# Logits of the last tile turned round, a running maximum for tiles 12 to 16, and outer products beside the scores, in attention followed by two mixtures of experts

**Trace summary.** The page is one execution under the profiler, slowest core; times in us unless marked ns, Lnnn a source line. Parts: engine busy times, 40 slices in busy tenths (PEclk is TensorE's granted clock), DMA queues, the critical chain, the costliest instruction groups (busy, mean ns, idle before and its releaser), DMA issues.

```text
span 983.0 us, 25607 instructions
## 1 busy us (share of the span) xinstructions
PE 964.4 (98%) x9726; PEld 896.5 (91%) x9726; DVE 726.2 (74%) x2018; ACT 561.6 (57%) x1368; POOL 617.2 (63%) x564
## 2 busy tenths in 40 slices
PE   7999999999999999999999999999999999999998
PEld 4777664599999999999999999999999999999998
DVE  7777751788887678767876787778768876886775
ACT  5767531554666675547554755475557654665542
POOL 4545320053878497849784978497849784978443
PEclk9999999999999999999999999999999999999999
DMA  6778679602002200220022002200220022001111
GB/s 203 248 289 279 249 271 395 262 26 87 2 2 86 87 2 2 87 87 2 1 87 86 2 2 87 87 1 2 87 87 1 2 87 87 1 2 39 49 44 65
DMA packets 36904, 87.70 MB, mean 89 GB/s; under 512 B 2992, under 2 KB 2992, under 8 KB 36784
## 3 DMA queue, kind: packets, MB, share of 16 engines
q1 hardware_dynamic: 36784, 86.07, 24.2%
HBM read 81.35 MB, written 4.72 MB: 88 GB/s over the span
## 4 chain that ended last, share of the span: by engine, by line
PE 88%; DVE 6%; DMA 3%; issue 1%; ACT 1%; SPq 0%; DVEq 0%; ACTq 0%
PE bank L901 22%; PE bank L905 21%; PE bank L903 21%; PE bank L861 7%; PE bank L624 3%; PE bank L657 3%; PE bank L613 2%; PE bank L792 2%; PE bank L844 2%; DMA early_raw<-slot_w_in 1%; PE bank L661 1%; DVE acc L1476 1%; DMA q_ring<-q_tiles 1%; DVE s_sum L1404 1%; DVE s_sum L1392 1%
## 5 line engine op out<-in xcount | busy, mean ns | idle before, releaser
L541 POOL TENSOR_TENSOR s_split<-s_sum,s_split 128x512 fp32r<-128x512 f32 x288 | 367.2, 1295 | 190.5 <-ACT s_split L1045 187.7
L1476 DVE SCALAR_TENSOR_TENSOR acc<-bank,gate_now,acc 128x256 f32<-128x256 f32 x441 | 223.5, 518 | 147.3 <-PE bank L905 146.5
L1045 ACT ACTIVATE s_split<-s_sum 128x512 fp32r<-128x512 f32 x288 | 181.6, 632 | 253.6 <-DVE s_sum L1387 138.5
L901 PE MATMUL bank<-t_split,s_split 128*128 128x256 f32 x1008 | 281.0, 279 | 3.2 <-DVE acc L1476 3.0
L903 PE MATMUL bank<-t_split,s_split 128*128 128x256 f32 x1008 | 278.9, 277 | 0.0
L905 PE MATMUL bank<-t_split,s_split 128*128 128x256 f32 x1008 | 278.9, 277 | 0.0
L901 PEld LDWEIGHTS bank<-t_split,s_split 128*128 128x128 f32 x1008 | 189.2, 188 | 8.1 <-DVE acc L1476 4.2
L905 PEld LDWEIGHTS bank<-t_split,s_split 128*128 128x128 f32 x1008 | 189.7, 188 | 0.0
L903 PEld LDWEIGHTS bank<-t_split,s_split 128*128 128x128 f32 x1008 | 189.3, 188 | 0.0
L901 PE MATMUL bank<-t_split,a 128*128 128x256 f32 x576 | 161.0, 280 | 0.3 <-DVE acc L1470 0.3
L903 PE MATMUL bank<-t_split,a 128*128 128x256 f32 x576 | 159.7, 277 | 0.0
(11 more groups left out here) (214 smaller groups left out, 1987.6 us busy)
## 6 DMA issues: line engine op xcount, KB each, us to landing
raw<-big_w_in SPq DMA_DIRECT2D x15, 2048.0 KB, 8.5
slot_raw<-slot_w_in SPq DMA_DIRECT2D x14, 1024.0 KB, 6.1
mid_raw<-slot_w_in SPq DMA_DIRECT2D x8, 1024.0 KB, 10.4
early_raw<-slot_w_in SPq DMA_DIRECT2D x5, 1024.0 KB, 7.7
q_ring<-q_tiles SPq DMA_DIRECT2D x18, 256.0 KB, 5.6
k_ring<-k_tiles SPq DMA_DIRECT2D x18, 256.0 KB, 5.9
out_rows<-acc SPq DMA_DIRECT2D x18, 256.0 KB, 2.0
v_ring<-v_rows SPq DMA_DIRECT2D x17, 256.0 KB, 2.7
```

The costliest lines, as they stand in the source:

```text
L541: pool.tensor_tensor(s_split[:, i, 1, :, :], s_sum[:, i, :, :], s_split[:, i, 0, :, :].bitcast(F32), ALU.subtract)\
L901: pe.matmul(to, left[:, 0, f, :], t_place(parity, k, 0)[:, f, :], start=(f == 0 and k in FRESH), stop=False, skip_group_check=k not in FRESH)
L1045: act.activation(s_split[:, i, 0, :, :], s_sum[:, i, :, :], ACT.Copy).then_inc(s_hi_ready, 1)
L1476: done = dve.scalar_tensor_tensor(out=to, in0=got, scalar=gate, in1=to, op0=ALU.mult, op1=ALU.add)
```

**Old kernel.**

| what | value |
|---|---|
| device time, median of 3 runs | 983.01 us (982.91 to 984.29) |
| the profiled execution | 985.04 us, span of the trace 983.0 us |
| granted TensorE clock | 1.00 in the whole span |
| TensorE busy | 964.4 us (98%) |
| VectorE, ScalarE, GpSimd busy | 726.2, 561.6, 617.2 us |
| chain that ended last | TensorE 88%, VectorE 6%, DMA 3% |
| TensorE idle for a releaser in 12 to 134 us | 1.0 us, for a tile of q |
| in the chain after 134.19 us | last logits 1.05 us, maxima turned 0.36, spreading of the maximum 0.40, dispatch of six tiles 1.96, scaled sum 0.76, fold 1.08, warm products 0.67 + 0.64 + 0.64 + 0.53 |

**Computes.**

```python
def _attn_ref(q, k, v):                      # batch 4, heads 8, seq 576, head_dim 64
    scores = scale * np.matmul(q, k.transpose(0, 1, 3, 2))
    rel = pos[:, None] - pos[None, :]
    bias = slopes[:, None, None] * (-np.abs(rel))[None, :, :]
    mask = (rel >= 0) & (rel < 128)
    scores = np.where(mask, scores + bias[None], -1000000000.0)
    attn = exp(scores - scores.max(-1)); attn = attn / (attn.sum(-1) + 1e-09)
    return np.matmul(attn, v)

def _moe_ref(x, phi, w1, w2):                # x 2304 x 512, phi 512 x 32, 8 experts of 4 slots, F 1024
    logits = x @ phi
    d = np.exp(logits - logits.max(0, keepdims=True))
    d /= d.sum(0, keepdims=True) + 1e-09
    slot_input = (d.T @ x).reshape(E, S_per_e, D)
    for e in range(E):
        slot_out[e] = np.maximum(slot_input[e] @ w1[e], 0.0) @ w2[e]
    c = np.exp(logits - logits.max(1, keepdims=True))
    c /= c.sum(1, keepdims=True) + 1e-09
    return c @ slot_out

def reference(...):
    x = _attn_ref(...) as 2304 x 512
    x = _moe_ref(x, ...)
    return _moe2_ref(x, ...)                 # 8 experts over all tokens, gates by 8 rounds of row and column scaling
```

**Modification.** The diff does four things. The value products of step g - 3 are split: the outer ones of the first head pair go right behind the scores of step g (except in two steps), the outer ones of the second pair come last, and the inner ones stand between. Tile 16's logits are made in a step earlier through another bank, and a running maximum over tiles 0 to 16 is taken, turned and spread inside attention, so tiles 12 to 16 are shifted by that maximum. The last tile's logits are made turned round (slots on partitions, copied to four groups of partitions), their maximum is taken along the row, the exponential is taken there, transposed back, and multiplied straight into the slot inputs; the sums of the other tiles are rescaled by a factor in the fold. The plain logits of the last tile, needed for the combine weights, and the combine softmax are moved behind the first weight parts.

```diff
--- before.py
+++ after.py
...
-    FIRST_TILES = 3
...
-    COMB_FROM = 4
+    LOGITS_FROM = 1
+    COMB_FROM = 8
...
         def logits_tile_due(g):
-            return (g - 6) // 2 if g >= 6 and g % 2 == 0 and (g - 6) // 2 < TILES else None
+            return (g - 6) // 2 if g >= 6 and g % 2 == 0 and (g - 6) // 2 < TILES - 2 else None
         def fold_tile_due(g):
-            return (g - 7) // 2 if g >= 7 and g % 2 and (g - 7) // 2 < TILES - 1 else None
+            return (g - 7) // 2 if g >= 7 and g % 2 and (g - 7) // 2 < TILES - 2 else None
+        RUN_STEP = QUADS + 1
+        assert x_tile_due(RUN_STEP) == TILES - 2 and fold_tile_due(RUN_STEP) == TILES - 3
...
-            pool.wait_ge(soft_vec, 4)
+            pool.wait_ge(pv_ready, QUADS)
...
-            def pv_quad(g):
-                t, half = divmod(g, 2)
-                if half == 0:
+            def values(u, rows, hp, j):
+                h = 2 * hp + j
+                return v_ring[rows, u % V_RING, h * HD:(h + 1) * HD]
+            def pv_to(side, hp, j):
+                return bank[(6, 2)[side]][j * HD:(j + 1) * HD, hp * HALF:(hp + 1) * HALF]
+            def pv_weights(g, rows, p, at, j, side):
+                col = at + (j + side) % 2 * HALF
+                return probs_t[rows, g % PROBS_T_RING, p, col:col + HALF]
+            def pv_begin(g):
+                t = g // 2
+                if g % 2 == 0:
                     if t == 0:
                         pe.wait_ge(v_cleared, 1)
                         pe.wait_ge(v_loaded[0], 16)
@@ -636,32 +655,31 @@
                     if t:
                         pe.wait_ge(x_t_copied[0], t)
                         pe.wait_ge(x_t_copied[1], t)
...
-                for p in range(GROUP_PAIRS):
-                    pe.wait_ge(probs_t_copied[p], g + 1)
-                    for side in range(2):
...
+            def pv_outer(g, p):
+                t, hp = g // 2, GROUP_PAIRS * (g % 2) + p
+                pe.wait_ge(probs_t_copied[p], g + 1)
+                for j in range(2):
+                    if not first_key(t, 0):
+                        pe.matmul(pv_to(0, hp, j), values(t - 1, slice(HALF, P), hp, j), pv_weights(g, slice(HALF, P), p, P, j, 0),
+                                  start=(p == 0), stop=(p == 1))
+                    last = pe.matmul(pv_to(1, hp, j), values(t + 1, slice(0, HALF), hp, j), pv_weights(g, slice(0, HALF), p, P, j, 1),
+                                     start=(p == 0), stop=(p == 1))
+                if p == 1:
+                    last.then_inc(pv_ready, 1)
+            def pv_inner(g, p):
+                t, hp = g // 2, GROUP_PAIRS * (g % 2) + p
+                pe.wait_ge(probs_t_copied[p], g + 1)
+                for side in range(2):
+                    alone = side == 0 and first_key(t, 0) > 0
                     for j in range(2):
...
-                last.then_inc(pv_ready, 1)
+                        pe.matmul(pv_to(side, hp, j), values(t, slice(0, P), hp, j), pv_weights(g, slice(0, P), p, (2 * P, 0)[side], j, side),
+                                  start=(p == 1 or alone), stop=(p == 0 or alone))
             def transpose_x(t):
                 pe.wait_ge(x_t_copied[0], t + 1)
@@ -673,27 +691,33 @@
                     last = pe.transpose(bank[7][:, j * P:(j + 1) * P], x_t[:, j, :], ident[:, :])
                 last.then_inc(x_ready, 1)
-            def slot_parts_of(t):
-                pe.wait_ge(x_written, t + 1)
+            def slot_parts_of(t, to):
+                if t < TILES - 2:
+                    pe.wait_ge(x_written, t + 1)
+                else:
+                    pe.wait_ge(scores_read, GROUP_HEADS * QUADS)
                 for j in range(DT):
-                    last = pe.matmul(bank[7][j * SLOTS:(j + 1) * SLOTS, 0:P], phi_sb[:, j, :], x_t[:, j, :], start=True, stop=True)
+                    last = pe.matmul(to[j * SLOTS:(j + 1) * SLOTS, 0:P], phi_sb[:, j, :], x_t[:, j, :], start=True, stop=True)
                 last.then_inc(parts_ready, 1)
-            def fold_parts(t):
+            def fold_parts(t, to):
                 pe.wait_ge(parts_copied, t + 1)
-                pe.matmul(bank[7][:, P:P + SLOTS], slot_parts[:, :], fold[:, :], start=True, stop=True).then_inc(logits_ready, 1)
-            def last_logits(t):
-                pe.wait_ge(x_t_copied[0], t + 1)
-                pe.wait_ge(x_t_copied[1], t + 1)
-                pe.wait_ge(scores_read, GROUP_HEADS * QUADS)
+                pe.matmul(to[:, P:P + SLOTS], slot_parts[:, :], fold[:, :], start=True, stop=True).then_inc(logits_ready, 1)
+            def last_logits_turned():
+                pe.wait_ge(x_t_copied[0], TILES)
+                pe.wait_ge(x_t_copied[1], TILES)
                 for j in range(DT):
-                    last = pe.matmul(bank[0][:, 0:SLOTS], x_t[:, j, :], phi_sb[:, j, :],
-                                     start=(j == 0), stop=(j == DT - 1))
+                    for a in range(GROUPS):
+                        last = pe.matmul(bank[3][a * SLOTS:(a + 1) * SLOTS, 0:P], phi_sb[:, j, :], x_t[:, j, :],
+                                         start=(j == 0), stop=(j == DT - 1))
+                last.then_inc(last_pe, 1)
+            def last_logits():
+                for j in range(DT):
+                    last = pe.matmul(bank[3][:, 0:SLOTS], x_t[:, j, :], phi_sb[:, j, :], start=(j == 0), stop=(j == DT - 1))
                 last.then_inc(logits_ready, 1)
@@ -704,8 +728,17 @@
                     pe.wait_ge(small_loaded, 32)
                 if g < QUADS:
                     score_quad(g)
+                if g == RUN_STEP + 1:
+                    pe.wait_ge(run_vec, 1)
+                    for a in range(GROUPS):
+                        last = pe.matmul(bank[1][a * SLOTS:(a + 1) * SLOTS, 0:P], run_stat[:, :], ident[:, :], start=True, stop=True)
+                    last.then_inc(run_pe, 1)
+                outer_first = 0 <= g - 3 < QUADS and g not in (SHARE_STEP, DISPATCH_STEP)
+                if outer_first:
+                    pv_begin(g - 3)
+                    pv_outer(g - 3, 0)
                 if fold_tile_due(g) is not None:
-                    fold_parts(fold_tile_due(g))
+                    fold_parts(fold_tile_due(g), bank[7])
                 if g == MAX_STEP:
                     pe.wait_ge(group_vec, 1)
                     pe.wait_ge(x_written, x_tile_due(g - 1) + 1)
@@ -725,20 +758,31 @@
                             .then_inc(x_used, 1)
                 if 0 <= g - 2 < QUADS:
                     transpose_quad(g - 2)
+                if g == RUN_STEP:
+                    slot_parts_of(TILES - 2, bank[0])
+                if g == RUN_STEP + 2:
+                    pe.wait_ge(run_vec, 2)
+                    pe.matmul(bank[1][:, P:P + SLOTS], ones[0:SLOTS, :], run_diag[:, :], start=True, stop=True).then_inc(run_pe, 1)
+                    last_logits_turned()
                 if x_tile_due(g) is not None:
-                    if x_tile_due(g) == TILES - 1:
-                        last_logits(TILES - 1)
                     transpose_x(x_tile_due(g))
+                if g == RUN_STEP:
+                    fold_parts(TILES - 2, bank[0])
                 if g == MAX_STEP:
                     pe.wait_ge(group_vec, 2)
-                if logits_tile_due(g) is not None and logits_tile_due(g) < TILES - 1:
-                    slot_parts_of(logits_tile_due(g))
+                if logits_tile_due(g) is not None:
+                    slot_parts_of(logits_tile_due(g), bank[7])
                 if g == SHARE_STEP:
                     pe.wait_ge(group_vec, 3)
                 if g == DISPATCH_STEP:
                     pe.wait_ge(group_stored, 1)
                 if 0 <= g - 3 < QUADS:
-                    pv_quad(g - 3)
+                    if not outer_first:
+                        pv_begin(g - 3)
+                        pv_outer(g - 3, 0)
+                    pv_inner(g - 3, 0)
+                    pv_inner(g - 3, 1)
+                    pv_outer(g - 3, 1)
...
-            warm(3)
-            pe.wait_ge(soft_vec, 1)
+            pe.wait_ge(run_act, 1)
+            for t in range(GROUP_TILES, TILES - 2):
+                rows = slice(t % GROUPS * SLOTS, (t % GROUPS + 1) * SLOTS)
+                pe.matmul(bank[4][rows, :], disp[:, t, :], x[:, t, :], start=True, stop=False).then_inc(x_used, 1)
+            pe.wait_ge(last_act, 1)
+            pe.matmul(bank[1][:, 2 * P:2 * P + SLOTS], last_disp_t, ident[0:SLOTS, 0:SLOTS], start=True, stop=True).then_inc(last_pe, 1)
+            pe.wait_ge(x_written, TILES - 1)
             for a in range(GROUPS):
-                last = pe.matmul(bank[6][a * SLOTS:(a + 1) * SLOTS, 0:P], stat_s[:, 0, :], ident[:, :], start=True, stop=True)
-            last.then_inc(soft_pe, 1)
-            warm(2)
-            pe.wait_ge(soft_vec, 2)
-            pe.matmul(bank[1][:, 0:SLOTS], ones[0:SLOTS, :], diag[:, :], start=True, stop=True).then_inc(soft_pe, 1)
-            warm(2)
```

(186 more changed lines are left out.)

**Estimate beforehand.** TensorE was taken to set the pace through attention, with the slot-weight queue taking over behind it. Gains of 3.7 + 2.3 - 0.7 = 5.3 us gave 977.7 us, range 973.5 to 982.0.

**Effect.** The edit hardly moved the run time (-0.17%).

The changed kernel takes 981.99 us (median of 20 executions, 980.21 to 984.21), the kernel before 983.53 us in the same comparison: a ratio of 0.9983, 95% interval 0.9977 to 0.9990, so 1.5 us less. The profiled execution took 982.08 us, its span is 980.0 us. The granted clock is 1.00 in it, the upper of its two levels (2.4 GHz).

The account below looks back on a forecast made before the run.

Parts of the forecast that it names:

- Step 1: Attention steps: outer products beside the scores remove one switch of 0.11 us in 34 of 36 steps, 3.7 us gained.
- counter-case: Attention: waiting for x_t ahead of the outer products stalls every second step 0.4 us, 7 us over 18 tiles, leaving 985 us.
- Step 2: End of attention: TensorE waits for x_t without scores ahead and for tile 16's folded logits, an estimated 1.5 us lost.
- Step 3: From attention's last copy of x_t to the first slot product: work leaves the path, 5.5 us instead of 9.3.
- Step 4: Slot-weight queue behind attention: its stream can start earlier, capped by idle time of 5 to 6 us; 0.7 us given back.

**Why the prediction was wrong.**

The prediction was 977.7 us, 5.3 us less than before, with 973.5 to 982.0 us as its range and 0.82 for faster. Measured were 981.99 us, 1.5 us less: just inside the range and on the forecast side, but under a third of the forecast size.

**The main cause.** Half of the outer products, moved right behind the scores, wait there for the copy of the previous tile's result (x_t), and in these steps the wait costs at least as much as the move gains. The prediction said of this wait that the copy "should just fit" behind the scores and put it at nothing; that is the step that failed. The move alone took the steps where no copy is due from 3.13 us down to 2.82, and those where one is from 3.43 us up to 3.48 or from 3.27 up to 3.49. With the outer products beside the scores only in the steps without a copy, and right behind the transposes, ahead of the inner products, in the others, and nothing else of the change undone, the kernel took 978.54 us, ratio 0.9951 against 0.9983 for the change as it is: about 3 us, which is most of what the prediction was short of. There the steps with the copy last 3.28 us: no wait, and half of the saving, probably because both inner groups still stand together. (The edit also takes the outer products back in the steps behind the last scores: in the traces 2.6 us of the gain over the change as it is are there when the last scores begin, and another 1.2 us at the last attention product.)

**Step 1, the outer products gain 0.11 us in each of 34 steps, 3.7 us: missed in both halves.** The mechanism was right and too small: it was read off one gap, 0.15 us from a 64-row product to a full-height one against 0.04 us to the scores, and the other switches that the order saves were left unpriced. Measured is 0.31 us in a step without a copy, 4.7 us over sixteen of them. The Trainium skill, "TensorEngine Tiling (Array Packing)", section Key Properties, says that changing the tiling mode drains TensorE; the two gaps and the shorter steps here agree with it, though no run separates the drain from the merging of the two inner groups. The other half was the sentence that the scores take about 0.6 us and the copy 0.39 us, so it should just fit. That counted the copy and not the way there and back. In the kernel with ScalarE's copy moved ahead of its exponentials, where both copying engines stand idle and ready, from the start of the last product to the first product that needs the copy it was 0.97 us (0.28 until the copy starts, 0.42 for VectorE's half of it, 0.27 until TensorE runs again), against 0.65 us of scores. On top of that ScalarE starts its copy late in the changed kernel in 13 of 16 steps; with the copy moved a step of 3.65 us became 3.45, but one of 3.48 us only became 3.45. So the fifteen steps with a copy did not gain but lost 3.2 us: 0.8 us in the one in which TensorE stood 0.90 us for ScalarE, 0.7 us in one that waits for a tile of q (5.10 us against 4.39, a wait that varies between executions), the rest in small parts. With 0.3 us lost ahead of them, in the step at 13.5 us, the last scores began 1.2 us earlier, not 3.7. The loss was named in the prediction as its counter-case, 0.4 us a tile and 7 us in all. That size was about right: by an estimate from the lengths of the thirteen steps in which the outer products stood ahead of the rest and a copy was due (what each grew, and the 0.31 us that it did not gain), it is 0.49 us a step, 6.4 us in all. What kept the kernel from 985 us is that the gain against it was larger than forecast too.

**Step 2, the end of attention loses 1.5 us: right in kind, 2.1 us in size.** From the last scores to the last product 10.31 us became 12.38. With the old order of products 11.8 us were measured, so about 1.5 us are the running maximum and the folded logits of tile 16, and 0.6 us more are outer products that wait for x_t where no scores stand ahead of them. The prediction named that wait and folded it into its 1.5.

**Step 3, the way from attention to the slots shrinks from 9.3 to 5.5 us: 9.5 to 6.9** (from the last product; from the last copy of x_t, as the prediction counted, 9.2 to 6.6). The sum followed the dependent chain (turned logits, maximum, exponential, small transpose). But TensorE takes its work in the order of the program, and transposing x (0.59 us) and dispatching tiles 12 to 15 (0.99 us) stand on it between the turned logits and the small transpose, while the maximum and the exponential run beside them. Steps 2 and 3 together make 0.5 us instead of 2.3, and these two parts of the change without the reorder measured 983.09 us, ratio 1.0001 (0.9991 to 1.0010): nothing that can be told from zero.

**Step 4, the weight queue keeps 0.7 us: smaller.** From the first slot product to the landing of the last weight part it is 42.36 us before and 42.60 us in the changed kernel, 42.64 us with ScalarE's copy of x_t moved ahead of its exponentials, and 42.86 us with the outer products beside the scores only where no x_t is due, where the first slot product comes 5.5 us earlier than before the change. With only one part of the change it is 42.18 us (the move of the outer products) and 42.34 us (the rest). The queue was thus no bound for gains of this size: of what was won at the first slot product 86 to 93% arrived at the last part in the changed kernel and the two made from it, and all of that at the end (797.3 us from the landing to the end of the span, before and after).

In sum: predicted 3.7 - 1.5 + 3.8 - 0.7 = 5.3, measured 1.2 - 2.1 + 2.6 - 0.2 = 1.5 us.

**What to carry to other kernels.**

A product moved ahead of work that used to cover its wait has to be charged with the whole round trip, from the last product through the copy and back to TensorE, not with the copy's own duration; here that is 0.97 us for a copy of 0.42. Where a move gains in every step but waits in every second one, make it only in the others. And when the chain between two stages is added up, add what TensorE has to do in order between its links.

**What the runs showed of the hardware that was not expected.**

The view of waits shows little of this stall. For the x_t copies it lists 4.3 us in the whole of attention in the changed kernel, and in the step at 38.92 us none, although its outer products begin at 39.88 us, 0.96 us after the scores began, and in the next step 0.65 us after them. The starts of the same product in two like steps show it:

```profile
38.92 0.83 PE L622 MATMUL bank<-k_ring,q_ring 64*64 64x192 f32 x16
39.88 0.24 PE L666 MATMUL bank<-probs_t,v_ring 64*64 64x64 f32 x1
...
42.40 0.83 PE L622 MATMUL bank<-k_ring,q_ring 64*64 64x192 f32 x16
43.05 0.22 PE L666 MATMUL bank<-probs_t,v_ring 64*64 64x64 f32 x1
```

The Trainium skill, "Perfetto Trace Analysis", section Per-engine timelines, says that TensorE's end times are estimated from the size of an instruction; the trace agrees: the scores are drawn with 0.83 us in both steps, although the next product starts 0.65 us after them in one, so the stall of 0.31 us in the other leaves a gap of only 0.13 us.

Two executions of the same kernel differ by 1.6 us at the start of the slot stage (143.41 and 141.84 us for the first slot product), 0.9 us of it in one step that waits for a tile of q; a change of this size has to be compared by stages in two traces, not by their spans.
